# The second layer's squared activations in tiles of 384 columns, on VectorE and ScalarE

**Profiler page.** One profiled execution on the slowest core, in us unless ns is written; L12 is line 12 of the kernel. 1 busy time (PEld: TensorE's weight loads), 2 busy tenths in 40 slices (PEclk: granted clock), 3 DMA queues, 4 the chain that ended last, 5 costly groups with the idle time before them and its releaser, 6 DMA issues.

```text
span 1005.7 us, 15271 instructions
## 1 busy us (share of the span) xinstructions
PE 953.1 (95%) x5224; PEld 856.7 (85%) x5224; DVE 696.6 (69%) x1132; ACT 372.8 (37%) x658; POOL 546.3 (54%) x401
## 2 busy tenths in 40 slices
PE   7989999999999999899999989999899998999998
PEld 5868878878888888688888888999889898999988
DVE  6865657746667555867755588877787868677676
ACT  4743344433354433433322243333433233233321
POOL 2433354535437455443333478777686868677751
PEclk9989999999999999999999999999999999999999
DMA  6612323341432222122222312212223222132211
GB/s 209 194 38 92 124 74 100 108 126 63 134 99 79 92 95 95 63 74 63 63 63 63 95 43 64 63 62 64 64 81 108 63 63 61 45 126 63 63 42 63
DMA packets 44354, 83.98 MB, mean 84 GB/s; under 512 B 5008, under 2 KB 6416, under 8 KB 44304
## 3 DMA queue, kind: packets, MB, share of 16 engines
q1 hardware_dynamic: 43872, 82.95, 26.6%
q10 hardware_dynamic: 432, 0.43, 0.1%
HBM read 78.64 MB, written 4.72 MB: 83 GB/s over the span
## 4 chain that ended last, share of the span: by engine, by line
PE 74%; DVE 16%; issue 3%; DMA 2%; POOL 2%; ACT 2%; SPq 1%; DVEq 0%; ACTq 0%; POOLq 0%
PE bank L614 65%; DVE hid L1234 6%; DVE hid L1237 4%; PE bank L529 3%; PE bank L553 3%; DMA raw_w<-weights 2%; POOL w_lo L400 1%; PE bank L541 1%; DVE hid L1195 1%; DVE acc L1206 1%; PE bank L526 1%; DVE acc L1107 1%; PE bank L564 1%; ACT w_hi L849 1%; DVE x_lo L1112 1%
## 5 line engine op out<-in xcount | busy, mean ns | idle before, releaser
L400 POOL TENSOR_TENSOR w_lo<-raw_w,w_hi 128x512 fp32r<-128x512 f32 x168 | 224.4, 1357 | 306.4 <-ACT w_hi L849 306.4
L614 PE MATMUL bank<-x_hi,w_hi 128*128 128x384 f32 (+3 forms) x816 | 296.2, 363 | 4.5 <-POOL x_lo L452 1.6
L614 PE MATMUL bank<-x_lo,w_hi 128*128 128x384 f32 (+3 forms) x816 | 291.3, 357 | 0.0
L614 PE MATMUL bank<-x_hi,w_lo 128*128 128x384 f32 (+3 forms) x816 | 291.2, 357 | 0.0
L614 PEld LDWEIGHTS bank<-x_hi,w_hi 128*128 128x128 f32 x816 | 155.5, 191 | 19.7 <-issue 2.5
L614 PEld LDWEIGHTS bank<-x_hi,w_lo 128*128 128x128 f32 x816 | 155.0, 190 | 16.1
L614 PEld LDWEIGHTS bank<-x_lo,w_hi 128*128 128x128 f32 x816 | 155.5, 191 | 14.2
L614 PE MATMUL bank<-w_hi,w2o_hi 128*128 128x384 f32 x384 | 132.3, 344 | 26.5 <-DVE acc L1206 23.3
L614 PE MATMUL bank<-w_hi,w2o_lo 128*128 128x384 f32 x384 | 129.8, 338 | 0.0
L614 PE MATMUL bank<-w_lo,w2o_hi 128*128 128x384 f32 x384 | 129.7, 338 | 0.0
L1107 DVE TENSOR_TENSOR acc<-bank,acc 128x512 f32 (+2 forms) x220 | 128.1, 628 | 0.0
(11 more groups left out here) (78 smaller groups left out, 1425.8 us busy)
## 6 DMA issues: line engine op xcount, KB each, us to landing
raw_w<-weights SPq DMA_DIRECT2D x240, 256.0 KB, 2.7
q_sb<-qT SPq DMA_DIRECT2D x16, 288.0 KB, 3.1
k_sb<-kT SPq DMA_DIRECT2D x32, 144.0 KB, 3.6
v_sb<-v_local SPq DMA_DIRECT2D x8, 390.0 KB, 4.7
out<-acc SPq DMA_DIRECT2D x2, 1536.0 KB, 7.7
v_sb<-v_strided SPq DMA_DIRECT2D x8, 325.0 KB, 3.9
out<-acc SPq DMA_DIRECT2D x4, 384.0 KB, 2.5
mask_sb<-consts_bf ACTq DMA_DIRECT2D x1, 224.0 KB, 3.9
```

Of the source, the lines that this page charges most:

```text
L400: nc.gpsimd.tensor_tensor(lo, raw_w[:, i, :], hi.bitcast(F32), ALU.subtract).then_inc(w_split[i], 1)
L614: mm = nc.tensor.matmul(ps[:, 0:width], w[:, col:col + P], x, start=(first and p == 0), stop=(last and p == 2), skip_group_check=True)
```

**Starting point.**

- time, median of 3: 1001.26 us (1000.88 to 1002.38)
- the profiled execution's own time: 1007.51 us
- its span: 1005.7 us
- granted TensorE clock, mean: 0.988
- PE busy: 953.1 us (95%)
- PEld busy: 856.7 us (85%)
- DVE busy: 696.6 us (69%)
- ACT busy: 372.8 us (37%)
- POOL busy: 546.3 us (54%)

**Reference program.**

```python
def reference(...):
    attn_out = _attn_ref(q, k, v)                  # (4, 8, 576, 64)
    x = attn_out.transpose(0, 2, 1, 3).reshape(2304, 512)
    x = _moe_ref(x, ...)                           # gated layer, 1536 wide
    return _moe2_ref(x, w_in, w_out)

def _moe2_ref(x, w_in, w_out):
    h = x @ w_in                                   # (2304, 2048)
    r = np.maximum(h, 0.0)
    g = r * r
    return (g @ w_out).astype(np.float32)
```

**Change tried.** The one squaring of 1152 columns (tiles 1 to 3) becomes three of 384, each directly behind the sum that fills its tile. The high part of 1536 columns on ScalarE and the low part on VectorE become four of 384 each, in the order of tiles 3, 1, 2, 0. VectorE adds output tile 0 of `down2` before it squares hidden tile 0, and the four low parts stand between the additions of the other output tiles. ScalarE makes the high parts of the weights' sums (`high_sums`) ahead of its ReLU, and the high parts of the output weights (`high_out`) behind those of the hidden tiles. The operations that prepare the next pair's operands move to later places of the step. `first_square` and `square` keep the old operations. `combine`, `high_out`, `low_operand` and `combine_tokens` are unchanged.

```diff
--- before.py
+++ after.py
@@ -91,6 +91,7 @@
 P1, P6, P7, P5, P2, P4, P3 = range(1, 8)
 COMBINED = 5
 U2, U3, C22, C21, C12 = range(1, 6)
+HIDDEN_ORDER = (3, 1, 2, 0)
 CREDIT = KC
 EARLY_BANKS, LATE_BANKS = 2, 4
 
@@ -753,7 +754,7 @@
             def down2(n, parity):
                 for i in range(2, PIECES2):
                     pe.wait_ge(w_split[i], sent2(i, n) + 1)
-                pe.wait_ge(h2_ready, n + 1)
+                pe.wait_ge(h2_ready, 4 * (n + 1))
                 for j in range(2):
                     for d in range(KC):
                         pe.wait_ge(out_added, TILES1 + TILES2 * n + KC * j + d + 1)
@@ -980,17 +981,18 @@
                         high_operand(pair + 1, e)
                 if n + 1 < STEPS2:
                     high_in(n + 1)
+                if n + 1 < STEPS2:
+                    high_sums(n + 1)
                 act.wait_ge(product_done, PRODUCTS * n + P2)
                 if n:
-                    act.wait_ge(h2_ready, n)
+                    act.wait_ge(h2_ready, 4 * n)
                 nc.scalar.activation(hid2[:, 0, :], up_ps[0][:, 0:TB], ACT.Relu).then_inc(relu11, 1)
-                if n + 1 < STEPS2:
-                    high_sums(n + 1)
-                high_out(n)
-                act.wait_ge(hid2_done, 2 * (n + 1))
                 if n:
                     act.wait_ge(out_done, TILES1 + TILES2 * (n - 1))
-                nc.scalar.activation(h2_hi[:, n % 2, :, :], hid2[:, :, :], ACT.Copy).then_inc(h2_hi_done, 1)
+                for i, tile in enumerate(HIDDEN_ORDER):
+                    act.wait_ge(hid2_done, 4 * n + i + 1)
+                    nc.scalar.activation(h2_hi[:, n % 2, tile, :], hid2[:, tile, :], ACT.Copy).then_inc(h2_hi_done, 1)
+                high_out(n)
 
 
         @block.vector
@@ -1194,22 +1196,35 @@
                     dve.wait_ge(combined, COMBINED * n + which - 1)
                 nc.vector.tensor_tensor(out, bank[:, 0:TB], other, ALU.add).then_inc(combined, 1)
 
-            def add_block(n, j):
+            def add_bank(n, j, d):
                 pair, part = divmod(n, PARTS2)
-                for d in range(KC):
-                    dve.wait_ge(out_done, TILES1 + TILES2 * n + KC * j + d + 1)
-                    to = acc[:, d, PAIR * pair + TB * j:PAIR * pair + TB * (j + 1)]
-                    ps = out_bank(d, LATE_BANKS)[:, 0:TB]
-                    if part == 0:
-                        nc.vector.tensor_copy(to, ps).then_inc(out_added, 1)
-                    else:
-                        nc.vector.tensor_tensor(to, ps, to, ALU.add).then_inc(out_added, 1)
-
-            first_ops = {0: (low_operand, B11), 1: (low_operand, B22), 2: (low_operand, T1), 3: (low_operand, T3),
-                         4: (combine_tokens, T4)}
-            middle_ops = {0: (low_operand, B21), 1: (combine_tokens, T1), 2: (combine_tokens, T3),
-                          3: (combine_tokens, T2), 7: (low_operand, T2)}
-            last_ops = {7: (low_operand, T4)}
+                dve.wait_ge(out_done, TILES1 + TILES2 * n + KC * j + d + 1)
+                to = acc[:, d, PAIR * pair + TB * j:PAIR * pair + TB * (j + 1)]
+                ps = out_bank(d, LATE_BANKS)[:, 0:TB]
+                if part == 0:
+                    nc.vector.tensor_copy(to, ps).then_inc(out_added, 1)
+                else:
+                    nc.vector.tensor_tensor(to, ps, to, ALU.add).then_inc(out_added, 1)
+
+            def square(n, which, tile):
+                dve.wait_ge(combined, COMBINED * n + which)
+                nc.vector.scalar_tensor_tensor(out=hid2[:, tile, :], in0=hid2[:, tile, :], scalar=0.0, in1=hid2[:, tile, :],
+                                               op0=ALU.max, op1=ALU.mult).then_inc(hid2_done, 1)
+
+            def first_square(n):
+                dve.wait_ge(relu11, n + 1)
+                nc.vector.tensor_tensor(hid2[:, 0, :], hid2[:, 0, :], hid2[:, 0, :], ALU.mult).then_inc(hid2_done, 1)
+
+            def low_hidden(n, i):
+                tile = HIDDEN_ORDER[i]
+                dve.wait_ge(h2_hi_done, 4 * n + i + 1)
+                nc.vector.tensor_tensor(h2_lo[:, n % 2, tile, :], hid2[:, tile, :], h2_hi[:, n % 2, tile, :].bitcast(F32),
+                                        ALU.subtract).then_inc(h2_ready, 1)
+
+            middle_ops = {0: (low_operand, B11), 1: (low_operand, B22), 2: (low_operand, T1), 3: (low_operand, T3),
+                          4: (combine_tokens, T4), 7: (low_operand, T2)}
+            last_ops = {0: (low_operand, B21), 1: (combine_tokens, T1), 2: (combine_tokens, T3),
+                        3: (combine_tokens, T2), 7: (low_operand, T4)}
             for n in range(STEPS2):
                 pair, part = divmod(n, PARTS2)
                 a, b, c, d = up_ps
@@ -1219,33 +1234,42 @@
                         work, e = ops[part]
                         work(pair + 1, e)
 
-                next_operand(first_ops)
                 dve.wait_ge(p1_copied, n + 1)
                 combine(n, U2, u2_sb[:, :], b, p1_sb[:, :])
                 combine(n, U3, u3_sb[:, :], c, u2_sb[:, :])
                 if n:
-                    dve.wait_ge(h2_ready, n)
+                    dve.wait_ge(h2_ready, 4 * n)
                 combine(n, C22, hid2[:, 3, :], d, u3_sb[:, :])
+                square(n, C22, 3)
                 next_operand(middle_ops)
                 combine(n, C21, hid2[:, 1, :], b, u3_sb[:, :])
+                square(n, C21, 1)
                 combine(n, C12, hid2[:, 2, :], d, u2_sb[:, :])
-                next_operand(last_ops)
-                dve.wait_ge(combined, COMBINED * (n + 1))
-                nc.vector.scalar_tensor_tensor(out=hid2[:, 1:4, :], in0=hid2[:, 1:4, :], scalar=0.0, in1=hid2[:, 1:4, :],
-                                               op0=ALU.max, op1=ALU.mult).then_inc(hid2_done, 1)
-                dve.wait_ge(relu11, n + 1)
-                nc.vector.tensor_tensor(hid2[:, 0, :], hid2[:, 0, :], hid2[:, 0, :], ALU.mult).then_inc(hid2_done, 1)
+                square(n, C12, 2)
                 if n == 0:
                     add_tiles(KC * (CHUNKS1 - 1), NBLK - 1, range(KC), LATE_BANKS, LAST)
+                    first_square(n)
+                    for i in range(4):
+                        low_hidden(n, i)
+                    next_operand(last_ops)
                 else:
-                    add_block(n - 1, 0)
-                dve.wait_ge(h2_hi_done, n + 1)
-                nc.vector.tensor_tensor(h2_lo[:, n % 2, :, :], hid2[:, :, :], h2_hi[:, n % 2, :, :].bitcast(F32),
-                                        ALU.subtract).then_inc(h2_ready, 1)
-                if n:
-                    add_block(n - 1, 1)
+                    add_bank(n - 1, 0, 0)
+                    first_square(n)
+                    add_bank(n - 1, 0, 1)
+                    low_hidden(n, 0)
+                    add_bank(n - 1, 0, 2)
+                    low_hidden(n, 1)
+                    add_bank(n - 1, 0, 3)
+                    low_hidden(n, 2)
+                    add_bank(n - 1, 1, 0)
+                    low_hidden(n, 3)
+                    add_bank(n - 1, 1, 1)
+                    add_bank(n - 1, 1, 2)
+                    next_operand(last_ops)
+                    add_bank(n - 1, 1, 3)
             for j in range(2):
-                add_block(STEPS2 - 1, j)
+                for d in range(KC):
+                    add_bank(STEPS2 - 1, j, d)
 
 
 # ---- launch: one core; the host only lays the arrays out
```

**Estimate beforehand.** TensorE paces the second layer, with one gap a step behind VectorE's 5.1 us path. Gain between 22 x 0.9 = 20 and 29.4 us, less 1 to 2, likeliest 26: 975 us, 969 to 985 in 8 of 10 cases.

**After the run.** The kernel now needs 1.4% less time.

| | before | after |
|---|---|---|
| time, median | 1001.82 us (1000.88 to 1004.06, 4 runs) | 988.06 us (985.66 to 993.17, 4 runs) |
| ratio | | 0.9863, 95% interval 0.9833 to 0.9894 |
| profiled execution's own time | 1007.51 us | 985.66 us |
| its span | 1005.7 us | 983.9 us |
| granted clock, mean | 0.988 | 0.996 |

The change saves 13.8 us where 26 were forecast, and the time lies above the forecast range. The two spans differ by 21.8 us, more than the medians do, because 6.3 us of that lie ahead of the second layer, in code that the change does not touch: ScalarE's first copy of product P1 starts at 587.0 us before and at 580.7 after. The second layer itself, from that copy to the start of the last one, went from 392.4 to 376.9 us, 15.5 less.

A forecast was written before the change was run, and what follows sets the result against it.

The forecast's parts named there:

- TensorE has one gap in each step: Second layer: TensorE waits 0.8 to 0.9 us a step for the first addition, 1.3 by the weight loads.
- The squares cost 2.46 us because they are 1152 columns, and 1.56 us for tile 0: VectorE's path behind the last sum: squares of tiles 1 to 3 2.46 us, tile 0 1.56, of 5.1 together.
- a way to a slower kernel: GpSimd, starting after tile 0's square, collides with VectorE's squares: period 17.3 us, about 1011 us; slower has chance 0.04.
- Cutting the squares takes them off the path: Behind the last sum stay one square (about 0.85 us) and the first addition, about 1.9 us against TensorE's 4.3.
- a delay of weights: ScalarE's weights come about 4 us later, GpSimd's 2 x 2.04 us of low parts too, but needed a step later.
- The longer waits of the steps with an extra operand are in the gain: Second layer: waits of steps with an extra operand ahead of the squares lie in the 29.4 us of idle time.
- VectorE has room: VectorE, busy some 13 of 16.9 us, can take the fixed cost of the added instructions.
- the seven that the forecast counted: Seven more instructions on VectorE, whose fixed cost is what the change adds.
- Up to 1 us at each pair boundary: The last operand's low part ends near when TensorE wants it: a loss of up to 1 us, twice.

The follow-up runs named there:

- the fastest: ScalarE squares hidden tile 0, against the kernel with operand operations where GpSimd reads nothing and the last low part later (978.50 us): 974.64 us, ratio 0.9727.

**Why the prediction was wrong.**

The forecast was 975 us, 969 to 985; measured were 988.06, a gain of 13.8 us instead of 26. **The main cause: VectorE's instructions that read two operands from SBUF are held up by GpSimd's that do the same, and the change moved work into that.** With GpSimd writing zeros instead of subtracting the second layer's weights, and nothing else altered, the changed kernel takes 963.10 us and the kernel before 965.71. So the change as such is worth about 2.6 us, hardly more than the scatter (the two intervals overlap), and the larger part of the 13.8 is held time that its order saves: about 36 us went with those subtractions before, and still 25 us after. (The writes are also shorter than the subtractions, so some of these figures may be that and not the holding.)

1. *TensorE has one gap in each step, behind VectorE's path of 5.1 us: right, with its size at the upper end.* The forecast took 0.9 to 1.3 us a step, on average 1.2. In the ten intervals without work for the next pair the step fell from 16.92 to 15.60 us, 1.3 us each and 13.1 together, and no wait was left. The third pair, which prepares nothing, runs exactly so.

2. *The squares cost 2.46 us because they are 1152 columns, and 1.56 us for tile 0: the wrong reading.* The forecast took both as sizes and scaled them. The timelines of the kernel before show what they are (VectorE, then GpSimd):

```profile
762.79 2.47 DVE L1234 SCALAR_TENSOR_TENSOR hid<-hid 128x1152 f32<-128x1152 f32 x1
765.19 1.64 DVE L1237 TENSOR_TENSOR hid<-hid 128x384 f32<-128x384 f32 x1
```

```profile
761.64 2.41 POOL L426 TENSOR_TENSOR w_lo<-s_raw,w_hi 128x1024 fp32r<-128x1024 f32 x1 [2.81 <-ACT w_hi L867]
763.99 3.99 POOL L400 TENSOR_TENSOR w2o_lo<-raw_w,w2o_hi 128x512 fp32r<-128x512 f32 x2
```

The square starts at 762.79, GpSimd's operation ends at 764.05, and the square ends 1.2 us after that. Then GpSimd's next one waits for the square, and the square of tile 0 for GpSimd: the two alternate, and neither page row has a wait in it, as the time held is inside the durations. The low part of all four tiles, 1536 columns, took 1.75 us, and the forecast had both figures before it: 1.56 us for a quarter of the columns cannot be size. The forecast knew of such collisions, but only as a way to a slower kernel (1011 us, with a chance of 0.04 for slower), and not as something already inside the durations that it scaled. The Trainium skill states the rule (SBUF — State Buffer): a VectorE instruction with two SBUF inputs contends with a GpSimd instruction that reads SBUF ("Who interferes with whom"), and the one that starts first has the shared ports for the whole instruction ("SBUF: two separate sides"). The traces here agree: with the squares alone cut, one that takes 0.56 us unheld started 0.1 us behind a GpSimd instruction of 2.39 us and ended 0.4 us behind it, 2.69 us in all. They also agree with the rule's other half, that one SBUF input does not contend: VectorE's additions from PSUM stay at 0.545 to 0.55 us in both kernels.

3. *Cutting the squares takes them off the path: right only together with the rest.* With the cut alone the kernel took 1026.65 us against 1001.98, slower by 2.5%, since a square of 0.56 us that meets a GpSimd operation waits for the rest of it whatever its own size (2.69 us in a plain step), and three small ones meet more of them than one large one does. With GpSimd writing zeros instead of subtracting the same kernel took 963.74 us. In the changed kernel the holding is dodged by order: ScalarE makes the high parts of the weights' sums ahead of its ReLU, which lets GpSimd's longest operation run earlier (undoing that costs 6.2 us, 994.29), and it makes those of the output weights behind the hidden tiles, which keeps GpSimd idle while the last squares run (it waits 122.4 us in all for those high parts, 10.2 before; this was not tried by itself). The forecast saw those two moves only as a delay of weights.

4. *The longer waits of the steps with an extra operand are in the gain, and VectorE has room (some 13 of 16.9 us busy): wrong, and this is the step that failed.* These twelve intervals gained 3.4 us together, where the forecast's 1.2 us each are 14; at 15.60 us they would have brought 20.4 more. There the operation stands behind the third sum while GpSimd's low part of 1024 columns runs (3.14 us instead of 0.96), a second follows at the step's end, and the low parts in quarters cost 3.8 us a step instead of the 1.75 of one piece. With GpSimd writing instead they cost 2.5 us, so some 0.7 us of that is the cutting itself and 1.4 the holding. Cutting added five instructions a step to VectorE (1132 to 1252 over 24 steps), not the seven that the forecast counted. VectorE was busy 93 of 100 us from 600 to 700 us, 80 before. Moving the operation to the step's head only passed the hold to the square behind it (984.09 us). With the operations where GpSimd reads nothing (983.50 us) VectorE was busy 15.3 of 16.0 us, and the step was still 16.4. With the last low part of a pair moved later that kernel took 978.50 us, and with ScalarE squaring tile 0 as well, one instruction of 0.5 us fewer on VectorE, 15.9 us a step and 974.64 in all: VectorE set those steps. With the operand operations at their old places and all else as changed it was 981.68 us, so the places that the change gave them cost 6.4.

5. *Up to 1 us at each pair boundary:* the last low part made TensorE wait 2.1 us, twice. Yet those intervals fell from 20.4 to 17.3. The place is a small part of that: with the operand operations at their old places and all else as changed they were 18.2.

Not settled: how the 20.4 us divide between holding and the late P1 copy, since both come from the same instructions; what the low parts would cost with operations that read but are as short as the writes (short ones do hold: beside GpSimd's sums of 0.74 to 1.2 us the square of tile 0 took 1.05 us, not 0.55); and why the interval behind step 1 grew (18.0 us before, 20.1 in the changed kernel, 21.0 in the fastest; 14.8 in the changed kernel with GpSimd's writes, so it too goes with GpSimd's work).

**What to carry to other kernels.**

Before a duration is scaled to another size, compare it with the same operation at the same size elsewhere in the trace, and lay the other engine's timeline beside it: 384 columns that take 0.55 us in one line and 1.6 in another are held, not large. Where VectorE and GpSimd both work from SBUF, cutting an instruction into three gives three chances to be held, each by the full length of what GpSimd runs then; place such pieces in GpSimd's gaps (here that is the order of ScalarE's high parts, 6.2 us for one of them), or move the work to ScalarE. A forecast for a mean step is to be checked against the steps that carry extra work, since here twelve of the 22 intervals gave 3.4 of 16.5 us.

**What the runs showed of the hardware.**

- The holding is large: 62.9 us of 1026.65 in the kernel with the squares alone cut, 36.5 us of 1002.25 in the kernel before, and 25 us of 988.06 in the changed one went when GpSimd's low parts of the second layer's weights became writes, which read nothing and are shorter.
- It is not lessened by a short instruction. One of 0.56 us took 2.69, one of 0.96 took 3.14, behind the same GpSimd operation of 2.4 us; GpSimd's operation itself took 2.72 when it started during a square of VectorE's.
- It moves rather than disappears: with GpSimd's operation of 1024 columns later, the operands' low parts fell from 2.23 to 1.13 us in the mean, and the squares rose from 0.88 to 1.21.
- GpSimd's writes did not hold VectorE: its squares of 384 columns were at 0.56 us in the mean, also one that ran while GpSimd wrote 1024 columns. The Trainium skill says so too (SBUF — State Buffer, "Who interferes with whom").
